# Rows of a token router by transposes, logits in four strips, and two expert products in one wide matmul

## The chip, the core and the metric

The kernel runs on one core of one Trainium2 chip. The metric is the device time of one execution in microseconds; the median of several timed runs counts. The engines of a core work side by side, each through its own queue in order: TensorE (matmuls; the load of the stationary operand is shown apart as PEld), VectorE (DVE), ScalarE (ACT), GpSimd (POOL) and SyncE (SP, which here only issues transfers). They wait for each other by semaphores.

## What is computed

Three layers stand one behind the other. The first takes the real part of a two-dimensional Fourier transform of four sequences of 3072 tokens with 256 channels. The second mixes each token with the one before it, and gates a squared-ReLU network of width 1024 with a sigmoid. The third sends each of the 12288 tokens to one of eight experts and keeps the first 384 tokens of each. The reference of the third, which the change touches most:

```python
logits = x @ w_gate                          # N x 8
expert_idx = np.argmax(logits, axis=1)
probs = np.exp(logits - logits.max(-1, keepdims=True))
probs /= probs.sum(-1, keepdims=True) + 1e-09
gate_w = probs[np.arange(N), expert_idx]
for i in range(N):                           # first come, first kept
    e = expert_idx[i]
    if counts[e] < capacity:                 # capacity 384
        disp[e, counts[e]] = x[i]; pos[i] = counts[e]; counts[e] += 1; keep[i] = True
h = np.maximum(np.einsum('ecd,edf->ecf', disp, w1), 0.0)
y = np.einsum('ecf,efd->ecd', h, w2)
out[i] = gate_w[i] * y[expert_idx[i], pos[i]]    # where keep[i], else 0
```

In the kernel the third layer's input is `x3`, with the channels on the partitions.

## The kernel before

The work has two phases. In the first, a loop (`walk`) runs over tiles of tokens: six of 512 tokens for the first sequence, then eight of 384 for each of the other three, 30 in all. A tile is cut into groups of 128 tokens, four or three (`GROUPS_IN`). For each tile, TensorE computes eight `up` products (weights `wk`), gates (`wr`) and eight `down` products (weights `wv`); between them stand pieces of the Fourier transform of the next sequence. Every number that needs more precision than one pass gives is held as two parts, a high one (fp32r) and the rest, a low one, and `product` (L305) computes high by high, high by low and low by high, three matmuls with a weight load each. ScalarE makes the high parts and VectorE the low ones. All engines run the same order of tiles; each function `before(n)` and `after(n)` writes the order of one engine out by hand.

Routing of tile n-1 stands inside `before(n)`. On TensorE, `route_rows` (L1411) multiplies each 128-token block of `x3`, as the stationary operand, with `fan`: 128 columns of the identity and 8 columns of the gate's weights, in full fp32, once for each half of the channels. That turns the block so that tokens stand on partitions (a row for the dispatch table), and gives a half of the logits, in one matmul of 136 columns. The four groups have a PSUM bank each (`tb`). ScalarE copies the logits first (`scores_out`, 16 elements a group), then the rows (`rows_out`, 256 a group), into the tile `rows`. VectorE (`route_choose`, L1071) adds the two halves of the logits, and takes the maximum, the difference to it, the chosen expert and the one-hot table `padded`, each step waiting for the one before. TensorE counts with it (`route_counts`, L1424): one small bf16 matmul for each group and one more. In a tile that isn't a sequence's first, TensorE's order is: two `up` matmuls, `route_rows`, eight more, `route_counts`, two more. VectorE then computes the places (`route_place`), and POOL scatters the rows into a table in DRAM by indirect transfers, one a group.

The loop is left as soon as all eight experts have their 384 tokens, which each engine reads from `least`. The second phase runs over the experts: eight `up` products of 384 columns (`expert_up`), then for each of three groups of 128 tokens (`SP`) eight `down` products with 256 columns into the bank `ybe[j]`, L1703. A row's gate is a column of `gate`, by which VectorE scales the result into `ye` (L1328), and POOL scatters it into the output. While one expert's downs run, the next expert's tokens are turned by six transposes (`turn`, L1651), and ScalarE and VectorE split its weights into high and low parts.

At the start SP issues all first loads in order: the transform's constants and tokens, then the weights, `fan` (two copies of the identity and two of the gate's weights), then the small constants.

Of the kernel before, what the change touches and what calls it, by code (L numbers as in the profile page):

```python
# [54 lines left out]
SPLIT = P + EXPERTS  # L55
ROW = 2 * SPLIT + 1
# [45 lines left out]
def build(nc, ins, out, cap):  # L102
# [69 lines left out]
    fan = ph("fan", [P, DH, SPLIT])  # L172
# [23 lines left out]
    logit = ph("logit", [P, GRP, EXPERTS])  # L196
# [13 lines left out]
    tb = [banks[6], vb[0], vb[1], lb]  # L210
# [7 lines left out]
    fan_in = sem("fan_in")  # L218
# [57 lines left out]
    scores_copied = sem("scores_copied")  # L276
# [23 lines left out]
    def product(pe, bank, operands, first=True, last=True):  # L300
# [5 lines left out]
        return done  # L306

# [86 lines left out]
    def halves_of(row):  # L394

        return row[:, 0:2 * SPLIT].rearrange("p (h c) -> p h c", h=DH)

# [3 lines left out]

    def rows_banks(m):

        return tb if GROUPS_IN[m] == GRP else [tb[0], tb[1], lb]

    def rows_order(m):

        return [GROUPS_IN[m] - 1] + list(range(GROUPS_IN[m] - 1))
# [78 lines left out]
    gate = sb("gate", [P, 2, SP])  # L487
    who = sb("who", [P, 2, SP], u32)
# [13 lines left out]
    ye_ready = sem("ye_ready")  # L502
    prob_ready = sem("prob_ready")
# [16 lines left out]
    with ctx:  # L520
        with nc.Block("main") as block:

            @block.sync
            def _(sp):
# [131 lines left out]
            def _(pool):  # L656
# [4 lines left out]
                pool.sem_inc(rows_free, 1)  # L661
# [16 lines left out]
                def route(m):  # L678
# [3 lines left out]
                    pool.wait_ge(row_copied, CREDIT + GROUPS_BEFORE[m + 1])  # L682
# [30 lines left out]
            def _(act):  # L713
# [81 lines left out]
                def scores_out(m):  # L795
                    act.wait_ge(rows_free, m + 1)
                    for k, g in enumerate(rows_order(m)):
                        act.wait_ge(rows_full, GROUPS_BEFORE[m] + k + 1)
                        nc.scalar.activation(halves_of(rows[:, g, :])[:, :, P:SPLIT], halves_of(rows_banks(m)[g])[:, :, P:SPLIT], ACT.Copy).then_inc(scores_copied, 1)

                def rows_out(m, part=slice(None)):
                    for g in rows_order(m)[part]:
                        nc.scalar.activation(halves_of(rows[:, g, :])[:, :, 0:P], halves_of(rows_banks(m)[g])[:, :, 0:P], ACT.Copy).then_inc(row_copied, 1)
# [933 lines left out]
```

## Time and profile before

| what | value |
|---|---|
| median of 3 timed runs | 593.54 us (592.6 to 593.97) |
| the profiled execution's own time | 593.21 us |
| its span, first to last instruction | 591.4 us |
| busy: TensorE / weight loads / VectorE / ScalarE / POOL | 577.7 / 536.3 / 449.3 / 319.7 / 94.5 us |
| mean granted TensorE clock | 0.999 of full speed |

The profile is of one execution. A time in it counts from the first instruction; a busy time is the union of an engine's instructions. Matmuls are pipelined, so a record lasts longer than the distance to the next one; a group "x12" in the timeline covers the time from the first start to the last end. A form such as 128*24 128x13 is a stationary operand of 128 rows and 24 columns and a moving one of 13 columns. An fp32 matmul that isn't a transpose has two records, an fp32r matmul or a transpose has one. "idle before" names what ended a wait.

### The profile page before, as it was taken

What the parts mean: (1) busy time and instruction counts of PE and PEld (TensorE: products, weight loads), DVE (VectorE), ACT (ScalarE), POOL (GpSimd) and SP (SyncE); (2) the same over time, 40 slices, a digit from 0 to 9 for tenths busy, and PEclk for the clock granted to TensorE, in tenths of its full rate; (3) what the DMA queues carried; (4) which work ended last, traced back from release to release, by engine and by line L of the source; (5) the groups of instructions that cost most, each with busy time, mean ns of one, the idle gap of its engine ahead of it and who ended that gap; (6) DMA issues with size and microseconds to landing.
All of it is one profiled execution on the core that took longest, in us unless ns stands there. A gap on an engine that the chain in (4) does not pass through costs nothing.

```text
span 591.4 us, 10584 instructions
## 1 busy us (share of the span) xinstructions
PE 577.7 (98%) x3564; PEld 536.3 (91%) x3564; DVE 449.3 (76%) x1140; ACT 319.7 (54%) x771; POOL 94.5 (16%) x99
## 2 busy tenths in 40 slices
PE   8999999999999999999999999999998999999996
PEld 5978888888888899999999999999998999999996
DVE  4689888877776688887998777678886677776672
ACT  2674646554546565555556454656557455565450
POOL 0710302020202010211022020102201111011111
PEclk9999999999999999999999999999999999999999
DMA  8429956241510005211011010016104954355000
GB/s 311 162 65 196 386 191 202 94 153 54 189 53 24 2 11 190 104 39 37 29 36 34 2 32 0 4 31 227 49 2 156 360 175 133 126 189 198 28 28 28
DMA packets 42365, 64.03 MB, mean 108 GB/s; under 512 B 4518, under 2 KB 31991, under 8 KB 42300
## 3 DMA queue, kind: packets, MB, share of 16 engines
q1 hardware_dynamic: 38556, 56.72, 29.6%
q0 software_dynamic: 3744, 6.52, 3.1%
q8 instruction: 32, 0.52, 0.4%
q14 instruction: 33, 0.27, 0.2%
HBM read 40.74 MB, written 26.63 MB: 114 GB/s over the span
## 4 chain that ended last, share of the span: by engine, by line
PE 89%; DVE 5%; issue 2%; SPq 1%; ACT 1%; DMA 1%; POOLq 0%; DVEq 0%; ACTq 0%
PE bank L305 69%; PE bank L1420 4%; PE bank L1460 3%; PE bank L1363 3%; PE bank L1375 2%; PE bank L1348 2%; DMA first_partner<-in_x 1%; PE bank L1651 1%; PE bank L1432 1%; DVE xt L999 0%; PE bank L1473 0%; SPq L528 0%; DVE square L1150 0%; PE bank L1660 0%; PE bank L1661 0%
## 5 line engine op out<-in xcount | busy, mean ns | idle before, releaser
L305 PE MATMUL bank<-k,wv 128*128 128x384 f32 (+1 forms) x768 | 159.0, 357 | 0.0
L305 PEld LDWEIGHTS bank<-k,wv 128*128 128x128 f32 x768 | 137.1, 188 | 11.2
L305 PE MATMUL bank<-xk,wk 128*128 128x384 f32 (+1 forms) x564 | 119.6, 357 | 0.0
L687 POOL DMA_INDIRECT dispatched<-rows,slot x54 | 57.7, 1069 | 351.0 <-DVE slot L1121 339.4
L305 PEld LDWEIGHTS bank<-xk,wk 128*128 128x128 f32 x564 | 100.1, 188 | 7.5
L818 ACT ACTIVATE relu<-bank 128x384 f32<-128x384 f32 (+1 forms) x130 | 68.6, 530 | 69.0 <-PE bank L305 52.5
L1150 DVE TENSOR_TENSOR square<-relu 128x384 f32<-128x384 f32 (+1 forms) x129 | 78.2, 608 | 28.2 <-ACT relu L818 23.6
L813 ACT ACTIVATE k<-square 128x384 fp32r<-128x384 f32 (+1 forms) x129 | 72.2, 560 | 17.0 <-DVE square L1150 16.8
L1145 DVE TENSOR_TENSOR k<-square,k 128x384 fp32r<-128x384 f32 (+1 forms) x128 | 77.2, 603 | 3.4 <-ACT k L813 3.4
L305 PE MATMUL bank<-down_w,he 128*128 128x256 f32 x576 | 72.0, 284 | 0.0
L305 PEld LDWEIGHTS bank<-down_w,he 128*128 128x128 f32 x576 | 70.4, 191 | 0.0
L1314 DVE SCALAR_TENSOR_TENSOR he<-bank,he 128x384 fp32r<-128x384 f32 x64 | 35.7, 558 | 35.3 <-ACT he L939 34.8
L939 ACT ACTIVATE he<-bank 128x384 fp32r<-128x384 f32 x64 | 31.5, 492 | 55.6 <-PE bank L305 29.4
L707 POOL DMA_INDIRECT out_rows<-ye,who x24 | 23.3, 973 | 117.5 <-DVE ye L1328 113.2
L1460 PE MATMUL bank<-xk,wk 128*128 128x384 f32 (+1 forms) x168 | 41.9, 371 | 0.0
L305 PE MATMUL bank<-xr,wr 128*128 128x384 f32 (+1 forms) x186 | 38.4, 354 | 0.0
L305 PEld LDWEIGHTS bank<-xr,wr 128*128 128x128 f32 x186 | 33.3, 188 | 2.4
L793 ACT ACTIVATE xr<-xr_raw 128x384 fp32r<-128x384 f32 (+1 forms) x34 | 19.1, 563 | 24.7 <-DVE xr_raw L1014 24.5
L1460 PEld LDWEIGHTS bank<-xk,wk 128*128 128x128 f32 x168 | 28.7, 188 | 1.6
L305 PE MATMUL bank<-xe,up_high 128*128 128x384 f32 x112 | 28.5, 335 | 1.5 <-DVE he L1314 1.5
L305 PE MATMUL bank<-xe,up 128*128 128x384 f32 x168 | 29.8, 334 | 0.0
L305 PEld LDWEIGHTS bank<-xe,up 128*128 128x128 f32 x168 | 29.2, 188 | 0.0
(151 smaller groups left out, 770.5 us busy)
## 6 DMA issues: line engine op xcount, KB each, us to landing
out_rows<-blank SPq DMA_DIRECT2D x16, 768.0 KB, 4.6
raw_up<-in_moe_w SPq DMA_DIRECT2D x8, 1024.0 KB, 5.4
raw_down<-in_moe_w SPq DMA_DIRECT2D x8, 1024.0 KB, 9.4
got<-dispatched SPq DMA_DIRECT2D x18, 409.5 KB, 3.1
x_area<-in_x SPq DMA_DIRECT2D x12, 384.0 KB, 5.9
y<-in_x SPq DMA_DIRECT2D x9, 384.0 KB, 6.6
dispatched<-blank SPq DMA_DIRECT2D x1, 3276.0 KB, 20.6
first_partner<-in_x SPq DMA_DIRECT2D x3, 384.0 KB, 6.0
```

What stands on the lines that cost most here:

```text
L305: done = nc.tensor.matmul(bank, w, x, start=first and i == 0, stop=last and i == len(terms) - 1)
L687: nc.gpsimd.indirect_dma_start(out=slots_dram, out_offset=bass.IndirectOffsetOnAxis(ap=slot[:, g:g + 1], axis=0), in_=rows[:, g, :], in_of ...
L707: nc.gpsimd.indirect_dma_start(out=out, out_offset=bass.IndirectOffsetOnAxis(ap=who[:, i, j:j + 1], axis=0), in_=ye[:, i, j, :], in_offset ...
L793: nc.scalar.activation(high[:, 0, h, 0:WIDTH[n]], raw[:, h, 0:WIDTH[n]], ACT.Copy).then_inc(x_high, 1)
L813: nc.scalar.activation(k2_at(0, n, f), square[:, f % 2, 0:WIDTH[n]], ACT.Copy).then_inc(k2_high, 1)
L818: nc.scalar.activation(relu[:, f % 2, 0:WIDTH[n]], up_bank(n, f)[:, 0:WIDTH[n]], ACT.Relu).then_inc(hb_drained, 1)
L939: nc.scalar.activation(he[:, 0, f, :], hbe[f % 3][:, 0:cap], ACT.Relu).then_inc(he_high, 1)
L1145: nc.vector.tensor_tensor(k2_at(1, n, f), square[:, f % 2, 0:WIDTH[n]], k2_at(0, n, f).bitcast(fp32), ALU.subtract).then_inc(squared, 1)
L1150: nc.vector.tensor_tensor(square[:, f % 2, 0:WIDTH[n]], relu[:, f % 2, 0:WIDTH[n]], relu[:, f % 2, 0:WIDTH[n]], ALU.mult).then_inc(square_ ...
L1314: nc.vector.scalar_tensor_tensor(he[:, 1, f, :], hbe[f % 3][:, 0:cap], 0.0, he[:, 0, f, :].bitcast(fp32), ALU.max, ALU.subtract).then_inc( ...
L1420: done = mm(into[g][:, h * SPLIT:(h + 1) * SPLIT], x3[:, h, g * P:(g + 1) * P], fan[:, h, :], start=True, stop=True)
L1460: done = mm(hb[f % 2][:, 0:WIDTH[n]], *terms[k], start=k == 0, stop=k == len(terms) - 1)
```

## The change

Two things are changed.

Rows: `fan` goes. `route_rows` now turns the blocks with the transposing matmul that the expert phase uses already (identity from the small constants), half by half: all groups of the first half, then, behind the logits, all groups of the second half. Two groups share a bank (`row_banks`: banks 6 and `vb[0]`), so ScalarE empties them with two copies of up to 512 elements a tile (`rows_out(m, k)`), and the counter `row_copied` counts pairs. The logits have matmuls of their own: the gate's weights, padded with zeros to 32 columns (`gate_w`), are the stationary operand, and for each of four strips of 32 tokens in every group the tokens are the moving one, 96 or 128 columns; strip s writes partitions 32s to 32s+31 of the bank `lb`. Both halves add up in PSUM. VectorE then transposes the bank in blocks of 32 by 32 into `scores`, which puts each token on its own partition; this stands where the add of the halves stood, and ScalarE copies no scores. POOL blanks `gate_w` and `rows` at the start, and SP waits for the former before it loads the gate's weights.

Experts: of the three matmuls of a down product, the two with the high part of `he` as the stationary operand become one with 512 columns, the high and the low weights side by side, into the two halves of a bank; the third adds to the half that holds the low weights' product. The halves are added later: ScalarE scales the second half into `ye_low`, and VectorE scales the first and adds `ye_low` in one instruction, for which it waits for ScalarE. The last group of the last expert stays as it was.

```diff
+STRIP = 32
+STRIPS = P // STRIP
-    fan = ph("fan", [P, DH, SPLIT])
+    gate_w = ph("gate_w", [P, DH, STRIP])
-    logit = ph("logit", [P, GRP, EXPERTS])
+    scores = ph("scores", [P, GRP, STRIP])
+    logit = scores[:, :, 0:EXPERTS]
-    tb = [banks[6], vb[0], vb[1], lb]
+    row_banks = [banks[6], vb[0]]
+    PAIRS = GRP // 2
+    def both(bank):
+        return bank[:, 0:2 * DIM].rearrange("p (w d) -> p w d", w=2)
+    def apart_low(e, j):
+        return (e, j) != (EXPERTS - 1, SP - 1)
+    def row_at(g, h):
+        return row_banks[g // 2][:, (g % 2) * DIM + h * P:(g % 2) * DIM + (h + 1) * P]
+    def strip_tokens(m, h, s):
+        return x3[:, h, 0:WIDTH[m]].rearrange("p (g s q) -> p s g q", s=STRIPS, q=STRIP)[:, s]
+    def strip_scores(m):
+        return lb[:, 0:GROUPS_IN[m] * STRIP].rearrange("p (g q) -> p g q", q=STRIP)
...
+                    sp.wait_ge(gate_blank, 1)
                     for h in range(DH):
-                        sp.dma_start(fan[:, h, 0:P], ins["c_small"][:, 2 * P:3 * P]).then_inc(fan_in, 16)
-                    for h in range(DH):
-                        sp.dma_start(fan[:, h, P:SPLIT], ins["moe2_w_gate"][h * P:(h + 1) * P, :]).then_inc(fan_in, 16)
+                        sp.dma_start(gate_w[:, h, 0:EXPERTS], ins["moe2_w_gate"][h * P:(h + 1) * P, :]).then_inc(gate_in_place, 16)
...
-                pool.sem_inc(rows_free, 1)
+                nc.gpsimd.memset(gate_w[:, :, :], 0.0).then_inc(gate_blank, 1)
+                nc.gpsimd.memset(rows[:, :, :], 0.0).then_inc(rows_free, 1)
...
-                def scores_out(m):
-                    act.wait_ge(rows_free, m + 1)
-                    for k, g in enumerate(rows_order(m)):
-                        act.wait_ge(rows_full, GROUPS_BEFORE[m] + k + 1)
-                        nc.scalar.activation(halves_of(rows[:, g, :])[:, :, P:SPLIT], ...).then_inc(scores_copied, 1)
-                def rows_out(m, part=slice(None)):
-                    for g in rows_order(m)[part]:
-                        nc.scalar.activation(halves_of(rows[:, g, :])[:, :, 0:P], ...).then_inc(row_copied, 1)
+                def rows_out(m, k):
+                    if k == 0:
+                        act.wait_ge(rows_free, m + 1)
+                    act.wait_ge(rows_full, m * PAIRS + k + 1)
+                    groups = pair(m, k)
+                    into = rows[:, groups, 0:2 * SPLIT].rearrange("p g (h c) -> p g h c", h=DH)[:, :, :, 0:P]
+                    held = row_banks[k].rearrange("p (g h c) -> p g h c", g=2, h=DH)[:, 0:groups.stop - groups.start]
+                    nc.scalar.activation(into, held, ACT.Copy).then_inc(row_copied, 1)
...
+                    for j in range(SP):
+                        if apart_low(e, j):
+                            act.wait_ge(ye_full, e * SP + j + 1)
+                            act.wait_ge(ye_ready, e * SP + j + 1)
+                            act.wait_ge(gate_step, 3 * e + 3)
+                            nc.scalar.activation(ye_low[:, j, :], ybe[j][:, DIM:2 * DIM], ACT.Copy, scale=gate[:, i, j:j + 1]).then_inc(ye_low_ready, 1)
...
-                    dve.wait_ge(scores_copied, GROUPS_BEFORE[m + 1])
+                    dve.wait_ge(scores_full, m + 1)
-                    step(nc.vector.tensor_tensor(logit[:, mine, :], shifted, rows[:, mine, SPLIT + P:2 * SPLIT], ALU.add))
+                    step(nc.vector.transpose(scores[:, mine, :], strip_scores(m)))
...
+                        if apart_low(e, j):
+                            dve.wait_ge(ye_low_ready, e * SP + j + 1)
+                            nc.vector.scalar_tensor_tensor(ye[:, i, j, :], ybe[j][:, 0:DIM], gate[:, i, j:j + 1], ye_low[:, j, :],
+                                                           ALU.mult, ALU.add).then_inc(ye_ready, 1)
...
                 def route_rows(m):
-                    order, into = rows_order(m), rows_banks(m)
+                    def turned(h):
+                        for g in range(GROUPS_IN[m]):
+                            done = nc.tensor.transpose(row_at(g, h), x3[:, h, g * P:(g + 1) * P], ident)
+                            if h == DH - 1 and (g % 2 or g == GROUPS_IN[m] - 1):
+                                done.then_inc(rows_full, 1)
+                    pe.wait_ge(x3_done, DH * (m + 1) + 1)
+                    turned(0)
+                    pe.wait_ge(x3_done, DH * (m + 2))
+                    pe.wait_ge(placed, m)
                     for h in range(DH):
-                        pe.wait_ge(x3_done, DH * (m + 1) + h + 1)
-                        for g in ...:
-                            done = mm(into[g][:, h * SPLIT:(h + 1) * SPLIT], x3[:, h, g * P:(g + 1) * P], fan[:, h, :], start=True, stop=True)
+                        for s in range(STRIPS):
+                            done = mm(strip_scores(m)[s * STRIP:(s + 1) * STRIP], gate_w[:, h, :], strip_tokens(m, h, s), start=h == 0, stop=h == DH - 1)
+                    done.then_inc(scores_full, 1)
+                    turned(1)
...
-                            done = product(pe, ybe[j][:, 0:DIM],
-                                           [(he[:, 0, f, cut], he[:, 1, f, cut], down_w[i][:, 0, f, :], down_w[i][:, 1, f, :])],
-                                           first=f == 0, last=f == FT - 1)
+                            if apart_low(e, j):
+                                mm(both(ybe[j]), he[:, 0, f, cut], down_w[i][:, :, f, :], start=f == 0, stop=False, skip_group_check=True)
+                                done = mm(ybe[j][:, DIM:2 * DIM], he[:, 1, f, cut], down_w[i][:, 0, f, :], start=False, stop=f == FT - 1, skip_group_check=True)
```

In `route_counts` the wait for a row's copy goes, since the bank of the counts holds no rows any more. Ahead of the first tile TensorE waits for the gate's weights and for the small constants, where it waited for `fan`.

## Rows read from the trace of the kernel before

**Rows 1.** The page, busy us of each engine (share of the span) and instructions.
```profile
PE 577.7 (98%) x3564; PEld 536.3 (91%) x3564; DVE 449.3 (76%) x1140; ACT 319.7 (54%) x771; POOL 94.5 (16%) x99
```

**Rows 2.** Stretches: busy us (x instructions) of each engine, granted clock, DMA.
```profile
230.65:251.47 20.82, 20.57 (x125) 20.18 (x125) 17.20 (x49) 11.58 (x28) 3.24 (x3) 1.00 0.49 174
449.06:466.66 17.60, 17.60 (x126) 17.60 (x127) 13.99 (x39) 10.85 (x31) 1.82 (x2) 1.00 0.89 306
```

**Rows 3.** Waits of TensorE: for whom, us in total, times, longest.
```profile
PE bank L1432 <- DVE padded L1094: 2.4, 9, 0.3
```

**Rows 4.** Instructions by line: count, duration in ns (least/median/most), first and last start.
```profile
L1420 PE MATMUL bank<-fan,x x216: 277/279/383, 57.3 to 439.2; 128*128 128x136 f32 x108
...
L1651 PE MATMUL bank<-small,got x48: 271/272/273, 442.7 to 563.4; 128*128 128x128 f32 x48
...
L1384 PE MATMUL bank<-x_area,c_third_sb x30: 192/193/215, 26.3 to 382.4; 120*24 120x13 f32 x30
...
L1350 PE MATMUL bank<-c_first_sb,apart x12: 217/218/219, 15.4 to 338.8; 128*1 128x65 f32 x12
...
L1432 PE MATMUL bank<-padded,ones x54: 176/176/194, 61.0 to 441.2; 128*128 128x32 bf16 x30, 128*128 128x40 bf16 x24
```

**Rows 5.** Timeline around the routing of a 384 tile: start, us, engine, line.
```profile
250.80 1.07 DVE L1164 TENSOR_TENSOR x<-gate_r,bank 128x384 f32<-128x384 f32 x2 [1.42 <-PE bank L305]
...
251.12 0.51 PE L1460 MATMUL bank<-xk,wk 128*128 128x384 f32 x2
251.13 0.19 PEld L1460 LDWEIGHTS bank<-xk,wk 128*128 128x128 f32 x1
...
251.47 1.59 PE L1420 MATMUL bank<-fan,x 128*128 128x136 f32 x12
...
252.82 1.66 PE L1460 MATMUL bank<-xk,wk 128*128 128x384 f32 x8
...
253.54 0.18 DVE L1089 TENSOR_REDUCE top<-logit 128x3 f32<-128x24 f32 x1
...
254.40 0.18 DVE L1094 TENSOR_TENSOR padded<-score,toprank 128x24 bf16<-128x24 f32 x1
...
254.73 0.23 PE L1432 MATMUL bank<-padded,ones 128*128 128x32 bf16 x3 [0.25 <-DVE padded L1094]
```

**Rows 6.** Timeline of a 512 tile, its downs and its routing.
```profile
79.61 4.02 PE L305 MATMUL bank<-k,wv 128*128 128x512 f32 x17
...
83.92 2.02 PE L1420 MATMUL bank<-fan,x 128*128 128x136 f32 x16
```

**Rows 7.** Timeline of TensorE: a 384 tile's gates, an expert's downs, the transposes.
```profile
255.27 2.26 PE L305 MATMUL bank<-xr,wr 128*128 128x384 f32 x12
...
454.37 3.03 PE L305 MATMUL bank<-down_w,he 128*128 128x256 f32 x24
457.24 0.82 PE L1651 MATMUL bank<-small,got 128*128 128x128 f32 x6
```

**Rows 8.** Timeline of TensorE: matmuls with one stationary column.
```profile
338.15 0.28 PE L1350 MATMUL bank<-c_first_sb,apart 128*1 128x65 f32 x2
```

**Rows 9.** Timeline of TensorE around matmuls with 24 stationary columns.
```profile
381.70 0.34 PE L305 MATMUL bank<-xk,wk 128*128 128x384 f32 x1
381.97 0.61 PE L1384 MATMUL bank<-x_area,c_third_sb 120*24 120x13 f32 x10
...
382.51 0.48 PE L1375 MATMUL bank<-c_third_sb,x_area 120*128 120x120 f32 x2
```

**Rows 10.** Groups of instructions by form: busy us, mean ns, idle before.
```profile
L989 DVE COPY x_area<-bank 120x195 f32<-120x195 f32 x12 | 4.3, 361 | 7.0 <-PE bank L1363 7.0
```

**Rows 11.** Timeline of VectorE where one expert ends and the next begins.
```profile
463.09 1.26 DVE L1328 TENSOR_SCALAR ye<-bank,gate 128x256 f32<-128x256 f32 x3
...
465.42 0.56 DVE L1314 SCALAR_TENSOR_TENSOR he<-bank,he 128x384 fp32r<-128x384 f32 x1 [1.07 <-ACT he L939]
```

**Rows 12.** Timeline of SP's queue: the issue of the loads of `fan`.
```profile
11.30 4.06 SPq L560 DMA_DIRECT2D fan<-in_c_small  x2
```

More of the change, by code:

```diff
@@ L217, in build @@
     wv_in = sem("wv_in")
-    fan_in = sem("fan_in")
+    gate_blank = sem("gate_blank")
+    gate_in_place = sem("gate_in_place")
     third_in = sem("third_in")
@@ L275, in build @@
     row_copied = sem("row_copied")
-    scores_copied = sem("scores_copied")
+    scores_full = sem("scores_full")
     onehot_ready = sem("onehot_ready")
@@ L392, in k2_at, with pair @@
         return k2[:, part, f % K2S, 0:WIDTH[n]]
-    def halves_of(row):
-        return row[:, 0:2 * SPLIT].rearrange("p (h c) -> p h c", h=DH)
+    def row_at(g, h):
+        return row_banks[g // 2][:, (g % 2) * DIM + h * P:(g % 2) * DIM + (h + 1) * P]
+    def pair(m, k):
+        return slice(2 * k, min(2 * (k + 1), GROUPS_IN[m]))
+    def strip_tokens(m, h, s):
+        return x3[:, h, 0:WIDTH[m]].rearrange("p (g s q) -> p s g q", s=STRIPS, q=STRIP)[:, s]
+    def strip_scores(m):
+        return lb[:, 0:GROUPS_IN[m] * STRIP].rearrange("p (g q) -> p g q", q=STRIP)
     def may_be_full(n):
         return GROUPS_BEFORE[n] * P >= SLOTS
[L402 to L408, printed above, removed]
     def prefix_of(m):
@@ L487, in build @@
     gate = sb("gate", [P, 2, SP])
+    ye_low = sb("ye_low", [P, SP, DIM])
     who = sb("who", [P, 2, SP], u32)
@@ L502, in build @@
     ye_ready = sem("ye_ready")
+    ye_low_ready = sem("ye_low_ready")
     prob_ready = sem("prob_ready")
@@ L793, in high_part @@
                     nc.scalar.activation(high[:, 0, h, 0:WIDTH[n]], raw[:, h, 0:WIDTH[n]], ACT.Copy).then_inc(x_high, 1)
-                def scores_out(m):
-                    act.wait_ge(rows_free, m + 1)
-                    for k, g in enumerate(rows_order(m)):
-                        act.wait_ge(rows_full, GROUPS_BEFORE[m] + k + 1)
-                        nc.scalar.activation(halves_of(rows[:, g, :])[:, :, P:SPLIT], halves_of(rows_banks(m)[g])[:, :, P:SPLIT], ACT.Copy).then_inc(scores_copied, 1)
-                def rows_out(m, part=slice(None)):
-                    for g in rows_order(m)[part]:
-                        nc.scalar.activation(halves_of(rows[:, g, :])[:, :, 0:P], halves_of(rows_banks(m)[g])[:, :, 0:P], ACT.Copy).then_inc(row_copied, 1)
+                def rows_out(m, k):
[6 more added lines that the diff above has]
+                    nc.scalar.activation(into, held, ACT.Copy).then_inc(row_copied, 1)
                 def route(m):
-                    scores_out(m)
-                    rows_out(m)
+                    for k in range(PAIRS):
+                        rows_out(m, k)
                 def square_high(n, f):
@@ L1327, in _ @@
                         dve.wait_ge(gate_step, 3 * e + 3)
-                        nc.vector.tensor_scalar(ye[:, i, j, :], ybe[j][:, 0:DIM], gate[:, i, j:j + 1], None, ALU.mult).then_inc(ye_ready, 1)
+                        if apart_low(e, j):
+                            dve.wait_ge(ye_low_ready, e * SP + j + 1)
+                            nc.vector.scalar_tensor_tensor(ye[:, i, j, :], ybe[j][:, 0:DIM], gate[:, i, j:j + 1], ye_low[:, j, :],
+                                                           ALU.mult, ALU.add).then_inc(ye_ready, 1)
+                        else:
+                            nc.vector.tensor_scalar(ye[:, i, j, :], ybe[j][:, 0:DIM], gate[:, i, j:j + 1], None, ALU.mult).then_inc(ye_ready, 1)
             @block.tensor
@@ L1702, in _ @@
                                     pe.wait_ge(down0_ready, f + 1)
-                            done = product(pe, ybe[j][:, 0:DIM],
-                                           [(he[:, 0, f, cut], he[:, 1, f, cut], down_w[i][:, 0, f, :], down_w[i][:, 1, f, :])],
-                                           first=f == 0, last=f == FT - 1)
+                            if apart_low(e, j):
+                                mm(both(ybe[j]), he[:, 0, f, cut], down_w[i][:, :, f, :], start=f == 0, stop=False, skip_group_check=True)
+                                done = mm(ybe[j][:, DIM:2 * DIM], he[:, 1, f, cut], down_w[i][:, 0, f, :], start=False, stop=f == FT - 1, skip_group_check=True)
+                            else:
+                                done = product(pe, ybe[j][:, 0:DIM],
+                                               [(he[:, 0, f, cut], he[:, 1, f, cut], down_w[i][:, 0, f, :], down_w[i][:, 1, f, :])],
+                                               first=f == 0, last=f == FT - 1)
                         done.then_inc(ye_full, 1)
```

26 lines of the change are left out of this document (9 added, 17 removed).

## The prediction

> **What bounds the kernel now.** I read the busy shares first: TensorE 98%, VectorE 76%, ScalarE 54% [rows 1]. The table of stretches says the same of the stages, at the full granted clock: a token tile of 384 has TensorE busy for 20.57 of 20.82 us, one expert for 17.60 of 17.60, while VectorE has 3.6 and ScalarE 6.7 to 9.2 us to spare [rows 2]. TensorE's own waits are short; the one that repeats is that of the counts (L1432) for the one-hot table of VectorE, nine times [rows 3]. So an edit counts by what it adds to TensorE's stream or takes from it. I price that stream by the distance between starts, since a record's duration contains the depth of the pipeline: a group of x records that lasts d, each lasting m, has a pitch of (d - m)/(x - 1). L1420 has 216 records, so 54 token groups are routed before the loop is left: six tiles of 512 tokens and ten of 384 [rows 4].
>
> **Rows: what is removed.** A product with `fan` is one fp32 matmul and two records: 54 groups by 2 halves are 108 matmuls, 216 records [rows 4]. Pitch (2.02 - 0.279)/15 = 0.116 us [rows 6]. 216 x 0.116 = **-25.1 us**.
>
> **Rows: the transposes.** 108 of them, one record each, as in the expert loop's `turn` (48 records for 48 transposes), where six stand among wide matmuls as they will here: (0.82 - 0.272)/5 = 0.110 us [rows 4, 7]. **+11.8 us**.
>
> **Rows: the strips.** Sixteen tiles by 2 halves by 4 strips are 128 fp32 matmuls, 256 records, with 32 stationary columns and 96 (80 matmuls) or 128 (48) moving ones. No row shows strips beside each other, so three things are bounded. Streaming: the fan takes 0.116 us for 136 columns, 0.85 ns a column, so 0.082 and 0.109 us; a narrow matmul keeps that rate, since the second record of the 65-column matmul with one stationary column starts 0.28 - 0.218 = 0.06 us after the first [rows 4, 8]. Loading: the 24-column weights of L1384 follow one another at (0.61 - 0.193)/9 = 0.046 us although only 13 columns stream behind each, and the 128 of a transpose at 0.110 [rows 4, 7, 9]; 32 columns lie between, near the first: I take 0.048. So a pair of records costs one streaming time plus one load, 0.130 and 0.157 us. 80 x 0.130 + 48 x 0.157 = **+17.9 us**. Ends: each strip wholly behind the other, 160 x 0.082 + 96 x 0.109 = 23.6; the loads not hidden either, 160 x 0.130 + 96 x 0.157 = 35.9; loads wholly hidden, one streaming time a pair, 11.8; all four strips at once, 256 records at the 0.027 us between the tiny count matmuls (three in 0.23, the last lasting 0.176), 6.9 [rows 4, 5]. I take the one plus one because it needs nothing that the rows don't show but the overlap itself.
>
> The Trainium skill has a rule on the second-lowest end: "TensorE: Matmul & The Clock Gate", Part 3, says that a weight load overlaps matmuls in flight only where the row groups differ; strips of full height share theirs. No run here shows it for strips; by that rule the pair keeps its load and the sum stays +3.1, without it the sum is -3.0.
>
> **Rows: into the narrow form and out of it.** From the last L305 start before L1384 (381.70) to the second L1375 start behind it (382.51 + 0.48 - 0.28 = 382.71) are 1.01 us; the pitches explain 0.175 + 10 x 0.045 + 0.11 = 0.735 [rows 7, 9]. The rest, 0.28 us, is what a narrow stretch costs beside its matmuls. The strips stand between transposes of full width, once a tile: 16 x 0.28 = **+4.5 us**. The first half's transposes are shorter than its fan (0.33 against 0.70 us), so the strips may ask for x3's second half before VectorE has it: 250.80 + 1.07 = 251.87 against 251.47 + 0.33 = 251.80 [rows 5]. That falls into the gap just counted; at nothing, up to 0.1 a tile if it doesn't.
>
> **Rows: the wait of the counts.** The last of the eight up matmuls starts at 252.82 + 1.66 - 0.34 = 254.14, the counts at 254.73: 0.59 us where the pitch is (2.26 - 0.34)/11 = 0.175. So 0.42 are lost, nine times [rows 3, 5, 7]. The change takes the ScalarE copies of the scores out of this chain and puts a block transpose for the add; I bound that by 0.18 (a 24-column step) and 0.36 (a 195-column copy out of PSUM) and take 0.27 [rows 5, 10]. New chain in a 384 tile from the last strip's start: 0.25 until VectorE begins (a narrow record lasts 0.19 to 0.22), 0.27, 0.05, 1.04 for the steps from 253.54 to 254.58, 0.15 to the counts: 1.76 us [rows 4, 5]. Meanwhile TensorE has 0.05 and 0.17 of the last strip and the way out, three transposes (0.33) and eight matmuls (1.4): 1.95. The wait goes, with 0.2 to spare: 9 x 0.42 = **-3.8 us**. What is late next is TensorE itself.
>
> **Experts.** For 23 of the 24 token groups, 8 x 23 = 184 times, three 256-column matmuls become one of 512 and one of 256. The columns stay; what goes is the fixed part of one matmul. Pitches: 256 columns, 24 from 454.37 to 457.24, 0.1196; 512 columns, 17 of the downs and two ups from 79.61 to the fan at 83.92, 0.227 [rows 6, 7]. 3 x 0.1196 - 0.227 - 0.1196 = 0.012 us, by 184: **-2.2 us**. Added: 23 ScalarE copies of 256 columns, and a wait of VectorE for each; behind that wait stand the next expert's low halves `he` on VectorE, and behind the copy its relu on ScalarE. Three such columns' scalings take VectorE 1.26 us (463.09 to 464.35), and then it idles 1.07 before the next `he`; ScalarE has 6.7 us an expert to spare [rows 2, 11]. So at nothing; if the cover were gone, a copy a group, 0.42 x 3, of which the 1.07 hide all but 0.2 to 0.3 an expert: 2.4 us.
>
> **The rest, at nothing.** SP: two loads of `fan` go, 4.06 us of issue from 11.30; the gate's loads now wait for a memset that POOL does first thing, and behind them stand only the constants, sent earlier than now [rows 12]. ScalarE does less: two row copies a tile for three or four, and no score copies.
>
> **Sum.** -25.1 + 11.8 + 17.9 + 4.5 - 3.8 - 2.2 = +3.1 us on the profiled execution's 593.21. That lies 0.33 under the median of the runs, 593.54, on which I put the same sum: 596.6 us.
>
> **Rivals.** (a) The loads hide: the next strip's weights go in while the current strip streams, as they land in columns that nothing uses; a pair costs one streaming time. Strips 11.8, sum -3.0: **590.5**. For it: a load shorter than the stream before it is hidden in all wide matmuls; against it: a load begins only with the matmul before. The sign turns where a mean pair costs (17.9 - 3.1)/128 = 0.116 us. (b) The strips don't run beside each other at all, so laying them side by side does nothing: sum +8.8, **602.3**. For it: no row shows two narrow matmuls overlapping; against it: they use different columns and partitions. (c) All four strips at once: sum -7.9, **585.6**; against it the two records of each matmul, neighbours in the queue. The Trainium skill, "TensorEngine Tiling (Array Packing)", Theoretical Speedup, allows up to four times for 32 columns, which leads to this case; no row bears it out. (d) Strips in series with loads that aren't hidden: +21.1, **614.6**; against it the 65-column row. (e) Strips as forecast, but the experts gain nothing, or lose to the new wait: 598.8 to 601.2.
>
> **How the numbers follow.** Forecast 0.34, (a) 0.28, (b) 0.20, (c) 0.05, (d) 0.05, (e) 0.08. The forecast's own range is 594.4 to 598.8 (loads of 0.045 to 0.06, up to 0.1 a tile for x3). The range that reaches to (a) and (b) and leaves out (c) and (d) is 588.5 to 604. A difference of 0.2%, 1.2 us, is about what a measurement of this kernel can tell. Faster by more: (a) without its upper edge, and (c): 0.32. Within: the edges of (a) and of the forecast: 0.14. Slower: 0.54.
>
> **What would show it.** Strips: the second and the third record start 0.08 and then 0.05 us later in a 384 tile; equal steps of 0.08 mean (b), a third record within 0.01 of the second means (a). Gaps of 0.1 before the first strip and 0.17 behind the last. Transposes at 0.11. No idle time of TensorE before the counts. In the experts 0.347 us for a 512 and a 256 together, and no wait of TensorE for `he`. The forecast is wrong if the strips of a 384 tile take under 0.8 or over 1.25 us.

## The result, and the profile after

The changed kernel takes 585.8 us (median of 4 runs, 584.71 to 586.03), the kernel before 593.23 beside it (4 runs, 592.6 to 593.97): a ratio of 0.9871 with an interval of 0.9856 to 0.9885, so 7.4 us less. The forecast was 3.1 us more, and its range began at 588.5. The time is that of rival (c), all four strips at once, 585.6 us.

The profiled execution after took 584.71 us, with a span of 582.9 and a mean granted clock of 0.999; before, the span was 591.4. The difference of the spans, 8.5 us, splits at the first and the last transpose of the expert phase, which both kernels have. Before they start at 442.7 and 563.4 [rows 4]; after:

```profile
L1683 PE MATMUL bank<-small,got x48: 270/272/273, 436.6 to 555.2; 128*128 128x128 f32 x48
```

So the token tiles, with all the routing, end 6.1 us earlier (442.7 - 436.6), the stretch from there to the last expert's transposes is 2.1 shorter (120.7 against 118.6), and the end 0.3 (28.0 against 27.7). The profiled execution after is the fastest of its four, so the spans differ by 1.1 us more than the medians.

The page's busy times answer [rows 1], and the stretches [rows 2]; the columns are the same:

```profile
PE 571.7 (98%) x3528; PEld 517.4 (89%) x3528; DVE 449.8 (77%) x1140; ACT 320.9 (55%) x718; POOL 95.5 (16%) x101
```

```profile
229.48:249.75 20.27, 20.27 (x136) 19.67 (x136) 17.25 (x49) 11.14 (x24) 3.24 (x3) 1.00 0.50 177
450.12:467.52 17.40, 17.40 (x104) 16.33 (x103) 12.84 (x36) 11.31 (x32) 2.93 (x3) 1.00 0.86 319
```

TensorE is still what bounds each stage: 20.27 of 20.27 us in a tile of 384 tokens, which took 20.82 before, and 17.40 of 17.40 in an expert, which took 17.60. The table of waits has lost the counts' wait for the one-hot table, 2.4 us in nine waits before [rows 3]; one of 0.2 us is left:

```profile
PE bank L1464 <- DVE padded L1117: 0.2, 1, 0.2
```

The timeline around the routing of a 384 tile answers [rows 5]: the transposes are L1443, the strips L1453, the counts L1464 and L1466.

```profile
229.13 0.52 PE L1492 MATMUL bank<-xk,wk 128*128 128x384 f32 x2
...
229.48 0.49 PE L1443 MATMUL bank<-small,x 128*128 128x128 f32 x3
229.80 1.02 DVE L1043 TENSOR_TENSOR xr<-xr_raw,xr 128x384 fp32r<-128x384 f32 x2
...
229.94 0.54 PE L1453 MATMUL bank<-x,gate_w 128*32 128x96 f32 x16
...
230.41 0.55 PE L1443 MATMUL bank<-small,x 128*128 128x128 f32 x3
...
230.71 1.66 PE L1492 MATMUL bank<-xk,wk 128*128 128x384 f32 x8
230.74 0.27 DVE L1111 STREAM_TRANSPOSE scores<-bank 128x96 f32<-128x96 f32 x1
...
231.91 0.18 DVE L1117 TENSOR_TENSOR padded<-score,toprank 128x24 bf16<-128x24 f32 x1
...
232.21 0.24 PE L1464 MATMUL bank<-padded,ones 128*128 128x32 bf16 x3
```

Sixteen records of strips last 0.54 us from the first start to the last end. Where they start within that is seen when the same view of TensorE is cut off earlier and earlier. These are its strip rows with the window ending at 230.00, 230.07, 230.16 and 230.25:

```profile
229.94 0.29 PE L1453 MATMUL bank<-x,gate_w 128*32 128x96 f32 x4
...
229.94 0.37 PE L1453 MATMUL bank<-x,gate_w 128*32 128x96 f32 x8
...
229.94 0.46 PE L1453 MATMUL bank<-x,gate_w 128*32 128x96 f32 x12
...
229.94 0.54 PE L1453 MATMUL bank<-x,gate_w 128*32 128x96 f32 x16
```

They come in four rounds of four. A record lasts 0.25 to 0.27 us, so the first four start within about 0.02 us; each later round ends 0.08 us behind the one before, the time that 96 columns take to stream. The loads of the first two rounds are out before the window ends at 229.99, when only four matmuls have started (the second round ends 0.08 us behind the first, so it starts at about 230.04):

```profile
229.94 0.16 PEld L1453 LDWEIGHTS bank<-x,gate_w 128*32 128x32 f32 x8 [0.20 <-DVE x L1187]
```

So four strips stream at a time, and the next weights of each go in while they do. In a tile of 512 tokens the later rounds are 0.109 us apart in the trace, the streaming time of 128 columns.

### The profile page after: what moved, and what is told of

The parts are those of the page before. It is cut to its first block, busy times and chain, and to the rows that moved or that the text cites. A ratio compares the mean times of both kernels' runs of the same rounds, so it can differ in the third digit from the quotient of the medians.

```text
span 582.9 us, 10466 instructions
## 1 busy us (share of the span) xinstructions
PE 571.7 (98%) x3528; PEld 517.4 (89%) x3528; DVE 449.8 (77%) x1140; ACT 320.9 (55%) x718; POOL 95.5 (16%) x101
## 4 chain that ended last, share of the span: by engine, by line
PE 88%; DVE 5%; issue 2%; ACT 2%; SPq 1%; DMA 1%; POOLq 0%; DVEq 0%; ACTq 0%
PE bank L310 55%; PE bank L1736 7%; PE bank L1492 6%; PE bank L1737 4%; PE bank L1391 3%; PE bank L1403 2%; PE bank L1443 2%; PE bank L1376 2%; PE bank L1453 1%; DMA first_partner<-in_x 1%; PE bank L1683 1%; DVE square L1173 1%; DVE xk_raw L1037 1%; DVE xt L1022 1%; ACT k L831 1%
## 5 line engine op out<-in xcount | busy, mean ns | idle before, releaser
L1173 DVE TENSOR_TENSOR square<-relu 128x384 f32<-128x384 f32 (+1 forms) x129 | 78.3, 609 | 28.2 <-ACT relu L836 23.4
L1736 PE MATMUL bank<-down_w,he 128*128 128x512 f32 x184 | 65.8, 399 | 0.0
L1737 PE MATMUL bank<-down_w,he 128*128 128x256 f32 x184 | 51.6, 281 | 0.0
L821 ACT ACTIVATE rows<-bank 128x512 f32<-128x512 f32 (+1 forms) x32 | 16.8, 530 | 37.8 <-PE bank L1443 37.8
```

The lines of the kernel that those rows point to most:

```text
L1173: nc.vector.tensor_tensor(square[:, f % 2, 0:WIDTH[n]], relu[:, f % 2, 0:WIDTH[n]], relu[:, f % 2, 0:WIDTH[n]], ALU.mult).then_inc(square_ ...
L1736: mm(both(ybe[j]), he[:, 0, f, cut], down_w[i][:, :, f, :], start=f == 0, stop=False, skip_group_check=True)
L1737: done = mm(ybe[j][:, DIM:2 * DIM], he[:, 1, f, cut], down_w[i][:, 0, f, :], start=False, stop=f == FT - 1, skip_group_check=True)
```

## The experiments

The theory after the result: the four strips stream beside each other, so that a strip matmul costs a quarter of its streaming time, loads included, and the rest of the change does what the prediction said. The rivals: the strips are as dear as forecast and another part gained what is missing (the experts, or less waiting); or they overlap only because the order of the queue puts different strips behind one another.

**Each part alone.** The first kernel is the changed one without the expert part, the second the one before with the expert part alone.

```diff
 # rows only
     def apart_low(e, j):
-        return (e, j) != (EXPERTS - 1, SP - 1)
+        return False
 # experts only: before.py with both(), apart_low(), ye_low on ScalarE,
 # the scaled add on VectorE and the two wide matmuls of the change
```

> The new rows with the old expert downs. New theory (all four strips run at once, 0.33 us a 384 tile and 0.44 a 512 tile): the new kernel's 585.8 us less the experts' share. There a 512 and a 256 matmul start 0.237 and 0.117 us apart where three of 256 took 0.362; 184 x 0.008 = 1.5 us come back: 587.3 us. Rival: TensorE's stall at the jump into the expert loop, 1.85 us before and 1.02 after, belongs to the expert edit, and 0.8 more come back: 588.1. By the forecast's pricing of strips this kernel would stand at 598.8.

> The old rows with the new expert downs. New theory: 593.2 - 1.5 = 591.7 us, no new wait of TensorE for the low halves. Rival (the shorter stall at the jump into the expert loop belongs to this edit): 590.9. By the forecast's 0.012 us a pair: 591.0. If the wait for the scaled second half cost what it hides: above 593.2.

Rows alone: 587.09 us, ratio to the kernel before 0.9906 (0.9885 to 0.9928), so 5.6 us less (4.3 to 6.8). Experts alone: 591.6 us, ratio 0.9983 (0.997 to 0.9996), 1.0 us less (0.2 to 1.8). Together 6.6, where the whole change gives 7.4: within the intervals the parts add up. The rows bring the gain, and the experts gain a little. The rival that another part gained it falls.

**The order of the strips.** The two loops over halves and strips are exchanged, so that the two halves of a strip, with the two records of each, follow one another.

```diff
-                    for h in range(DH):
-                        for s in range(STRIPS):
+                    for s in range(STRIPS):
+                        for h in range(DH):
```

> The changed kernel with the two loops around the strips exchanged: both halves of one strip, then the next strip, so that four records of the same 32 columns stand one behind the other. If strips overlap only as far as their records are neighbours in TensorE's queue (one strip's four records 0.082 apart, the next strip beside the last of them): 4 x 0.25 + 0.08 = 1.09 us instead of 0.33 in a 384 tile, 1.45 instead of 0.44 in a 512 tile, 10 x 0.76 + 6 x 1.0 = 13.6 us more: 599.4 us. If TensorE takes records of other strips ahead of a waiting one, the order is nothing: 585.8. If the two records of one matmul run at once as well, half of that: about 592.

585.48 us, ratio 0.9869 (0.9848 to 0.9891): the order is worth nothing. The strip rows of its timeline, cut at 230.09, 230.16, 230.25 and 230.33, show four rounds again, though four records in a row now belong to one strip:

```profile
230.00 0.32 PE L1453 MATMUL bank<-x,gate_w 128*32 128x96 f32 x4
...
230.00 0.40 PE L1453 MATMUL bank<-x,gate_w 128*32 128x96 f32 x8
...
230.00 0.48 PE L1453 MATMUL bank<-x,gate_w 128*32 128x96 f32 x12
...
230.00 0.56 PE L1453 MATMUL bank<-x,gate_w 128*32 128x96 f32 x16
```

The starts inside a round are wider apart, 13 to 18 ns in the trace where they were 6 to 7, and that is all. The rival in which strips overlap only as neighbours in the queue falls with it.

**Which records make a round.** Every strip's first-half matmul counts up a semaphore that nobody waits for, or in strip order the last matmul of each of the first three strips; the record that does so carries a mark in the trace.

```diff
 # order of the change
                             done = mm(strip_scores(m)[...], gate_w[:, h, :], strip_tokens(m, h, s), ...)
+                            if h == 0:
+                                done.then_inc(strip_mark, 1)
 # order strip by strip
+                            if h == DH - 1 and s < STRIPS - 1:
+                                done.then_inc(strip_mark, 1)
```

> The changed kernel; each of the four strip matmuls of the first half raises a semaphore of its own when it is done, so that its last record is marked in the trace. If the two records of a matmul are issued side by side, as the fan's are, records 2, 4, 6 and 8 of a tile are marked; if all first records are issued before all second ones, records 5 to 8. Time as the changed kernel, 585.8 us, to 0.5.

> This is the order strip by strip of the earlier run (the first strip's two halves, then the second strip's, and so on), and the matmul of the second half of each of the first three strips counts up a semaphore that nobody waits for. In the record of a tile's sixteen strip matmuls, by start, the theory that each strip takes its records in order but TensorE doesn't hold the strips to the order of the queue against each other puts all three counted records among the last four (the fourth round). The theory that the four records of a round belong to one strip, so that queue order holds, puts them 4th, 8th and 12th. The time is that of strip by strip within 0.2%: 585 to 587 us in one look.

In the order of the change the marks stand on the 5th to 8th record by start, in all sixteen tiles, so the second records of all four first matmuls are the second round, and the first round is their first records. In strip order the three marks stand on the 13th to 15th, again in all tiles, and the 16th is the last strip's last. A round is thus one record of each strip in either order: the first record of the fourth strip starts ahead of the second record of the first. The times of these single runs were 586.35 and 587.75 us, 0.05 and 0.75 above what was expected. Their traces have 2.6 and 2.3 us of a stall that is told at the end, where that of the changed kernel has 1.0.

**The price of one more set of strips, and of one more set in a single strip.** The strips' work is done once more into unused columns of the bank, first in the four strips, then all of it on the partitions of the first. The results of the added matmuls are not used.

```diff
+                    again = lb[:, GRP * STRIP:GRP * STRIP + GROUPS_IN[m] * STRIP].rearrange("p (g q) -> p g q", q=STRIP)
+                    for h in range(DH):
+                        for s in range(STRIPS):
+                            mm(again[s * STRIP:(s + 1) * STRIP], gate_w[:, h, :], strip_tokens(m, h, s), start=True, stop=True)
 # and in the second kernel
+                            mm(again[0:STRIP], gate_w[:, h, :], strip_tokens(m, h, s), start=True, stop=True)
```

> The changed kernel with the eight strip matmuls of a tile done a second time beforehand, into unused columns of the same bank, each on its own 32 partitions. New theory (four strips at once, each waiting only for its own former record): four more rounds of 0.082 us in a 384 tile, 0.109 in a 512 tile, 10 x 0.33 + 6 x 0.44 = 5.9 us more than the changed kernel's 585.7: 591.6 us. By the forecast's pricing (one streaming time and one load a pair): 17.9 more, 603.6. In series: 609.3.

> As the run that does the strips twice, but the eight additional matmuls all write partitions 0 to 31, so that they use the same 32 columns of the array. New theory: they stand one behind the other, 16 more rounds a tile, 160 x 0.082 + 96 x 0.109 = 23.6 us more than 585.7: 609.3 us, with steps of 0.082 between starts. If it is the narrow form by itself that is cheap and not the four strips side by side: as the strips twice, 591.6.

Strips twice: 590.95 us, ratio 0.9966 (0.9956 to 0.9977), 5.2 us above the changed kernel. That is the price of the strips by an experiment, where the prediction had 17.9. One strip more: 608.57 us, ratio 1.0258 (1.0241 to 1.0275), 22.8 us above the changed kernel for the same 256 records. The prediction's end for strips wholly behind one another was 23.6. By these medians the four strips give 22.8/5.2 = 4.4 times. They come from other runs than those of the changed kernel; by the ratios to the kernel before, timed beside each, the two sets cost 5.6 and 22.9 us, 4.1 times. The timelines of TensorE tell it without the scatter of the runs. First strips twice, then one strip more (the added matmuls are L1454, the real strips L1457, the up matmuls L1496):

```profile
231.68 0.51 PE L1496 MATMUL bank<-xk,wk 128*128 128x384 f32 x2
...
232.49 0.54 PE L1454 MATMUL bank<-x,gate_w 128*32 128x96 f32 x16
232.84 0.51 PE L1457 MATMUL bank<-x,gate_w 128*32 128x96 f32 x16
233.29 0.55 PE L1443 MATMUL bank<-small,x 128*128 128x128 f32 x3
233.59 0.59 PE L1496 MATMUL bank<-xk,wk 128*128 128x384 f32 x2
```

```profile
238.91 0.52 PE L1496 MATMUL bank<-xk,wk 128*128 128x384 f32 x2
...
239.72 1.43 PE L1454 MATMUL bank<-x,gate_w 128*32 128x96 f32 x15
240.91 0.28 PE L1457 MATMUL bank<-x,gate_w 128*32 128x96 f32 x3
240.98 0.25 PE L1454 MATMUL bank<-x,gate_w 128*32 128x96 f32 x1
241.01 0.55 PE L1457 MATMUL bank<-x,gate_w 128*32 128x96 f32 x13
...
241.79 0.42 PE L1496 MATMUL bank<-xk,wk 128*128 128x384 f32 x1
```

From the two up matmuls ahead of the routing to those behind it pass 230.71 - 229.13 = 1.58 us in the changed kernel, 233.59 - 231.68 = 1.91 with strips twice and 241.79 - 238.91 = 2.88 with one strip more: 0.33 and 1.30 us more. Over the sixteen tiles of the traces these differences add up to 6.0 and 23.4 us, 3.9 times.

In the first, the real strips start 0.35 us behind the added ones. In the second, fifteen records in one strip take 1.43 - 0.25 = 1.18 us from the first start to the last, 0.084 each, which is one streaming time: even within a strip the load is hidden. And three records of the real strips start 0.07 us ahead of the last added one, though they stand behind it in the program. I read them as those of the other three strips, whose columns were free. But these had been free all along: the three start only when one added record and the first strip's two real ones, three in all, are left to wait ahead of them. In strip order three records of a strip wait as well while other strips start. Whether three is a limit, no run was made to tell.

**The way into the narrow form.** The strips of the first half go ahead of its transposes and those of the second between the halves, so that there are two narrow blocks a tile.

```diff
 # strips(h): the four strip matmuls of half h
                     pe.wait_ge(x3_done, DH * (m + 1) + 1)
+                    pe.wait_ge(placed, m)
+                    strips(0)
                     turned(0)
                     pe.wait_ge(x3_done, DH * (m + 2))
-                    pe.wait_ge(placed, m)
-                    for h in range(DH):
-                        for s in range(STRIPS):
-                            done = mm(...)
-                    done.then_inc(scores_full, 1)
+                    strips(1).then_inc(scores_full, 1)
                     turned(1)
```

> The changed kernel with the strips' first half ahead of the first transposes and only the second half between the transposes: the same matmuls, but twice into the narrow form and out of it a tile. If that costs 0.28 us each time: 16 x 0.28 = 4.5 more than 585.7: 590.2 us. Rival: the gap ahead of the strips is the wait for x3's second half and the one behind them the last strip's own time; then nothing is added: 585.7.

589.15 us, ratio 0.9944 (0.9918 to 0.9969): 3.4 us above the changed kernel for 16 more narrow blocks, 0.21 us each. By the ratios to the kernel before it is 4.3 us, 0.27 each. Either way it is nearer to the expectation with a price; the prediction had 0.28. The timeline shows both blocks:

```profile
231.09 0.51 PE L1495 MATMUL bank<-xk,wk 128*128 128x384 f32 x2
231.53 0.37 PE L1449 MATMUL bank<-x,gate_w 128*32 128x96 f32 x8
231.83 0.55 PE L1443 MATMUL bank<-small,x 128*128 128x128 f32 x3
232.31 0.37 PE L1449 MATMUL bank<-x,gate_w 128*32 128x96 f32 x8
...
232.91 0.42 PE L1495 MATMUL bank<-xk,wk 128*128 128x384 f32 x1
```

The last wide start ahead of the first block is 231.09 + 0.51 - 0.34 = 231.26, so the entry takes 0.27, where an up matmul's own pitch is 0.175. From up to up pass 232.91 - 231.09 = 1.82 us, 0.24 more than in the changed kernel; over the sixteen tiles it is 4.0 us, 0.25 a block.

**The wide downs, with the two halves of the weights side by side.** In the change, the 512 columns of a down are two pieces of 256 that lie apart in SBUF. Here they are neighbours.

```diff
-    down_w = [sb(f"down_w{i}", [P, 2, FT, DIM], fp32r) for i in range(2)]
+    down_w = [sb(f"down_w{i}", [P, FT, 2, DIM], fp32r) for i in range(2)]
```

> The changed kernel with the high and low down weights of an expert kept side by side, so that the 512 moving columns of the merged matmul are one piece and not two pieces of 256 far apart. The merged matmul now takes 0.237 us on average where 512 columns in one piece took 0.227 in the first phase. If the jump between the pieces costs it: 184 x 0.01 = 1.8 us less, 583.9 us. Rival: the 0.237 is from something else (the bank that is written, the engines that read): 585.7, and slower by a little if the scattered writes of the split cost the other engines.

584.96 us, ratio 0.9867 (0.985 to 0.9883), which can't be told from the change; the mean distance from a 512-column matmul to the next start stays 0.237 us. The jump between the pieces isn't what holds the wide downs above the 0.227 forecast. Where they are longer can be seen in the trace of the changed kernel. Ahead of an expert's transposes, and in the last expert, which has none, a wide down's start is followed by the next after 0.230 us; behind the transposes after 0.315 the first time and 0.236 on average from then on. Why they are slower behind the transposes stays open.

## Why the prediction was wrong

**The step that failed** is the strips' term, and in it the sentence on overlap: "the second record of a strip uses the same 32 columns of the array as its first and must come behind it", and the next strip's "weights come in turn, and a load begins when the matmul before it starts". The first half holds: a strip's records are one streaming time apart. But I let the queue pass on that wait. I had the pair as the unit, one streaming time and one load, because I took the second record to hold up the next strip. The marked runs show that it doesn't: the other strips' first records start ahead of it, in both orders. The second half is wrong as well, since eight loads are out when four matmuls have started, and one strip alone runs at 0.084 us a record with its load. The term is four rounds a tile, 4 x 0.083 = 0.33 us and 4 x 0.109 = 0.44, in sum 10 x 0.33 + 6 x 0.44 = 5.9 us; one more set measured 5.2 by the medians and 6.0 in the trace. The prediction had 1.04 and 1.26 us a tile, 17.9 in all. With 5.9 its sum turns from +3.1 to -8.9; the profiled execution shows -8.5, the medians -7.4.

The row for (c) that the prediction had, tiny count matmuls 0.027 us apart, gave 6.9 us. The picture, four strips at once, was right; that its price was near the truth is luck, for the row stands for another thing: it bounded what TensorE can start, while the strips are bounded by what each of them streams. What I held against (c), that the two records of a matmul are neighbours, decided nothing, and I gave it a chance of 0.05. With the next strip held up by its neighbour gone, (c) was the plain reading of four strips on columns and partitions of their own, which I had used as an argument against (b).

The Trainium skill, "TensorEngine Tiling (Array Packing)", Theoretical Speedup, allows up to four times for 32 columns; the 6.0 against 23.4 us of the two added sets agree. The Trainium skill, "TensorE: Matmul & The Clock Gate", Part 3, says that matmuls keep the order of the queue in their starts and that loads overlap only where row groups differ. For strips of full height the eight early loads say otherwise of the loads, and the measurement decides; the rounds of the strip-by-strip runs say otherwise of the starts, unless the compiled program holds another order than the source.

**What was right.** The transposes: (0.49 - 0.27)/2 = 0.11 us apart, as forecast. The narrow form: from the last transpose of the first half, 229.48 + 0.49 - 0.27 = 229.70, to the second of the next half at 230.41 + (0.55 - 0.27)/2 = 230.55 are 0.85 us; two transposes and four rounds explain 0.55, so 0.30 are left, where 0.28 was forecast. The wait of x3's second half lies inside it, as said: weight loads of L1453 waited for it 14 times, 2.6 us in all, 0.2 a time, and the gap isn't wider for it.

**The counts' wait** is gone as forecast, but with nothing to spare. Over the sixteen tiles the distance from the matmul ahead to the counts is 4.0 us less in sum, where 3.8 was forecast. The chain is longer than the 1.76 us that I worked out: the last strip starts at 229.94 + 0.54 - 0.25 = 230.23, and the counts at 232.21, 1.98 us later. VectorE begins 0.51 behind the last strip, not 0.25. A strip's record lasts 0.25, where I had taken 0.19 to 0.22; and I left out that VectorE isn't free: it still makes the low parts `xr` (L1043), up to 229.80 + 1.02 = 230.82, and starts the block transpose at 230.74, as the second of them runs out. In strips twice, where the strips come later, it starts 233.42 - (232.84 + 0.51) = 0.07 us behind their end. The block transpose took 0.27 in a 384 tile, as assumed. First the row of strips twice, then groups of the changed kernel:

```profile
233.42 0.28 DVE L1111 STREAM_TRANSPOSE scores<-bank 128x96 f32<-128x96 f32 x1
```

```profile
L1111 DVE STREAM_TRANSPOSE scores<-bank 128x96 f32<-128x96 f32 x10 | 2.8, 276 | 0.0
...
L1353 DVE SCALAR_TENSOR_TENSOR ye<-bank,gate,ye_low 128x256 f32<-128x256 f32 x23 | 10.4, 478 | 10.6 <-ACT ye_low L970 10.6
...
L970 ACT ACTIVATE ye_low<-bank,gate 128x256 f32<-128x256 f32 x23 | 10.1, 472 | 17.1 <-PE bank L1737 17.1
```

The cover is TensorE's own work, three transposes and eight up matmuls, which last as long: the last of these starts at 230.71 + 1.66 - 0.34 = 232.03, 0.18 before the counts, which is its own pitch. By these numbers a chain longer by a VectorE step, 0.2 us, would bring the wait back; that wasn't tried.

**The experts** gained less than the 2.2 us. Rows of the timeline, with a wide and a narrow down in turn (first of the changed kernel, then of the one before):

```profile
447.34 0.39 PE L1736 MATMUL bank<-down_w,he 128*128 128x512 f32 x1
...
450.12 0.81 PE L1683 MATMUL bank<-small,got 128*128 128x128 f32 x6
450.69 0.48 PE L1736 MATMUL bank<-down_w,he 128*128 128x512 f32 x1
...
451.12 0.39 PE L1736 MATMUL bank<-down_w,he 128*128 128x512 f32 x1
451.36 0.28 PE L1737 MATMUL bank<-down_w,he 128*128 128x256 f32 x1
451.47 0.40 PE L1736 MATMUL bank<-down_w,he 128*128 128x512 f32 x1
...
456.42 0.34 PE L1692 MATMUL bank<-xe,up 128*128 128x384 f32 x1
```

```profile
457.81 6.00 PE L305 MATMUL bank<-down_w,he 128*128 128x256 f32 x48
463.65 0.34 PE L1660 MATMUL bank<-xe,up 128*128 128x384 f32 x1
```

A pair takes 0.35 us here. Over all 184, a wide down's start is followed by the next after 0.237 us and a narrow one's after 0.117, in sum 0.354; three of before took 3 x 0.1207 = 0.362 in the same count. That is 0.008 x 184 = 1.5 us, by the trace, and 1.0 (0.2 to 1.8) by the run of the experts alone. Ahead of the transposes the forecast's 0.012 a pair is there: eight pairs take 450.12 - 447.34 = 2.78 us, where it was 2.87 [rows 7], 0.011 each. The sixteen pairs behind them take 456.42 - 450.69 = 5.73, where it was 463.65 - 457.81 = 5.84, 0.007 each. The mis-sized step is the 0.227 for 512 columns, taken from another place and used for both. The covers held: VectorE's scaled add costs 478 ns, as its scaling did (479), its waits for `ye_low` (10.6 us) stand in time that it had, and TensorE shows no wait for `he` in any expert but the first, where before had one too (0.7 us against 1.5); it is told at the end.

**By stretches.** With the strips at 5.9 the routing's terms are -25.1 + 11.8 + 5.9 + 4.5 - 3.8 = -6.7 us; the stretch up to the first expert is 6.1 shorter, and 6.4 if it is counted from the first routing, which starts at 57.6 where it was 57.3 [rows 4]. The experts' 1.5 are in the 2.1 and 0.3 of the rest; most of what is over is a stall at the first expert, told at the end.

## What to carry to other kernels

Matmuls with 32 stationary columns on four strips of partitions cost a quarter of their streaming each, with their loads, in both orders that were run, and about 0.2 to 0.3 us a block for going in and out of the narrow form. So keep them in one block; the order inside it didn't matter where a strip had four records in a row, but behind sixteen of one strip the others came late. When a forecast hangs on one thing that no row shows, as the overlap here, the range should hold both its ends: I left out the end that a plain reading of independent strips gave, because of an order in the queue that I had not seen to matter. Merging two matmuls with the same stationary operand into a wider one saves only the fixed part of one, here some 0.008 us.

## What the runs showed of the hardware

TensorE starts matmuls of other strips ahead of one that waits for its own strip; that is the reading of the marked records and of the three that passed the last one of the full strip. The trace doesn't show the order in which the compiled program holds the records, so that it is TensorE that moves them, and not the compiler, is argued. One thing in the trace of one strip more speaks for it. There the matmul that stands last in the program, and releases VectorE, is the 30th of a tile's 32 records by start; two records of the first strip start behind it. In the changed kernel its semaphore counts up 0.04 us behind its record's end (strip by strip 0.07), here 0.19 in a 384 tile, which is 0.06 behind the end of the last of the 32. So the semaphore waited for records that started later, and VectorE begins behind the end of all of them, 241.01 + 0.55 = 241.56:

```profile
241.65 0.28 DVE L1111 STREAM_TRANSPOSE scores<-bank 128x96 f32<-128x96 f32 x1 [1.04 <-PE bank L1457]
```

At the jump into the loop over the experts TensorE stands still for a time that differs from trace to trace. The next up product there waits for the first low half `he` of VectorE. That half and the next weight load, first in the changed kernel, then in strip by strip:

```profile
441.36 0.56 DVE L1337 SCALAR_TENSOR_TENSOR he<-bank,he 128x384 fp32r<-128x384 f32 x1 [2.56 <-ACT he L956]
...
442.03 0.30 PEld L310 LDWEIGHTS bank<-xe,up_high 128*128 128x128 f32 x2 [0.97 <-issue]
```

```profile
441.41 0.56 DVE L1337 SCALAR_TENSOR_TENSOR he<-bank,he 128x384 fp32r<-128x384 f32 x1 [2.35 <-ACT he L956]
...
443.77 0.30 PEld L310 LDWEIGHTS bank<-xe,up_high 128*128 128x128 f32 x2 [2.45 <-issue]
```

In the first the load starts 0.1 us behind the end of `he`, 441.36 + 0.56 = 441.92, so there the stall is this wait. In the second `he` ends at 441.97, and for the 1.8 us from there nothing in the profile releases TensorE. The stall was 1.0 us after and 0.8 in the traces of the rows alone, the experts alone, strips twice, two narrow blocks and the side-by-side weights, with the load 0.1 to 0.2 behind the end of `he` in each. It was 1.8 in the trace of before and 2.3 to 2.6 in strip by strip, the two marked kernels and one strip more, with the load 1.2 to 2.0 behind it. Kernels that hold both parts of the change have it short and long, and each part alone has it short, so I take it for no part of the change; 0.8 of the 8.5 us between the two profiled spans is this, and it is about of the size by which the runs of one kernel scatter. What makes it long wasn't tried and stays open.
